# Two-stage attention ahead of two MLPs: the second unit's scores turned ahead of the last batch's transposes

### What does this kernel compute?

```python
def sm_attn(qq, kk, vv):                      # scale = 1 / sqrt(64)
    s = scale * np.matmul(qq, kk.transpose(0, 1, 3, 2))
    s = s - np.max(s, axis=-1, keepdims=True)
    a = np.exp(s)
    a = a / (np.sum(a, axis=-1, keepdims=True) + 1e-09)
    return np.matmul(a, vv)

p_packed = sm_attn(p, k, v)                   # batch 8, 8 heads, 32 queries on 576 keys, width 64
out = sm_attn(q, p_packed, p_packed)          # 576 queries on the 32 packed rows
x = out.transpose(0, 2, 1, 3).reshape(B * S, H * D)      # 4608 x 512
xn = x / np.sqrt(np.mean(x * x, axis=-1, keepdims=True) + 1e-06) * rms_g
g = xn @ w_gate                               # 512 -> 1536, and w_val alike
x = silu(g) * (xn @ w_val) @ w_out            # 1536 -> 512
h = x @ w_in                                  # 512 -> 2048
result = (h * (1.0 / (1.0 + np.exp(-1.702 * h)))) @ w_out2
```

### Which lines change?

On TensorE, in step b, the transposes of unit 1 of batch b - 1 go from ahead of `t1(b + 1, 1)` to behind `turn(b, 1)`, and those of unit 2 from ahead of `s1(b + 2)` to behind it. On ScalarE the copies of `a1` (`front_a1T`, parts 1 and 2) go ahead of the copy of unit 1. On VectorE the subtraction of unit 1, which overwrites that unit of `a2`, gets a wait for the transposes of it.

```diff
@@ scalar, step @@
             back_copy(b, 1)
+            if b + 1 < B:
+                front_a1T(b + 1, 1)
+                front_a1T(b + 1, 2)
             if b >= 1:
                 copy_aT(act, b - 1, 1, ps[T2_BANKS[1]])
             if b == B - 1:
                 scale.split_hi(act, 0, 0)
-            if b + 1 < B:
-                front_a1T(b + 1, 1)
-                front_a1T(b + 1, 2)
             if b >= 1:
                 copy_aT(act, b - 1, 2, ps[T2_BANKS[2]])
@@ vector, back_sub @@
             dve.wait_ge(max2_done, NU * b + j + 1)
+            if j == 1 and b >= 1:
+
+                dve.wait_ge(t2_done, NU * b - NU + 2)
             e = a2[0:n, cs[0]:cs[-1] + 1, :].rearrange("p c (h k) -> p (c h) k", k=NP)
@@ tensor, step @@
             s2(b, 1)
-            if b >= 1:
-                transpose_a2(pe, b - 1, 1, ps[T2_BANKS[1]])
             if b + 1 < B:
                 t1(b + 1, 1)
                 t1_rest()
@@
             turn(b, 1)
             if b >= 1:
-                pe.wait_ge(aT_done, NU * b - NU + 2)
-                transpose_a2(pe, b - 1, 2, ps[T2_BANKS[2]])
+                transpose_a2(pe, b - 1, 1, ps[T2_BANKS[1]])
             if b + 2 < B:
                 pe.wait_ge(a1T_done, 3 * b + 6)
                 s1(b + 2)
+            if b >= 1:
+                pe.wait_ge(aT_done, NU * b - NU + 2)
+                transpose_a2(pe, b - 1, 2, ps[T2_BANKS[2]])
```

### What did one profiled run look like?

One profiled execution on the slowest core, in us unless ns is written; L12 is line 12 of the kernel. 1 busy time (PEld: TensorE's weight loads), 2 busy tenths in 40 slices (PEclk: granted clock), 3 DMA queues, 4 the chain that ended last, 5 costly groups with the idle time before them and its releaser, 6 DMA issues.

```text
span 1571.1 us, 29186 instructions
## 1 busy us (share of the span) xinstructions
PE 1537.3 (98%) x10808; PEld 1357.8 (86%) x10808; DVE 761.3 (48%) x1418; ACT 647.3 (41%) x1362; POOL 614.4 (39%) x629
## 2 busy tenths in 40 slices
PE   6979999999999999999999999999999999999999
PEld 3548889898989889898999989898988898989898
DVE  4774545445454544446444534444534544544343
ACT  4665444444454544444433323333323333323232
POOL 1336434434343434434454434433433433432222
PEclk9989999999999999999999999999999999999999
DMA  9982212212121212112336456547456546544642
GB/s 378 401 311 68 97 54 77 73 56 90 37 96 30 84 53 82 67 63 102 129 136 261 156 231 221 210 163 286 166 202 246 204 169 261 193 195 177 232 182 106
DMA packets 63082, 249.24 MB, mean 159 GB/s; under 512 B 5392, under 2 KB 22800, under 8 KB 46864
## 3 DMA queue, kind: packets, MB, share of 16 engines
q1 hardware_dynamic: 62992, 248.01, 41.9%
HBM read 200.28 MB, written 47.71 MB: 158 GB/s over the span
## 4 chain that ended last, share of the span: by engine, by line
PE 92%; DVE 4%; ACT 2%; issue 1%; DMA 1%; POOL 0%; SPq 0%; DVEq 0%; ACTq 0%
PE ps L1548 25%; PE ps L1526 22%; PE ps L1163 19%; PE ps L1176 18%; PE ps L220 3%; PE ps L129 1%; DVE max L686 1%; PE ps L834 1%; PE ps L845 1%; PE ps L801 0%; DVE sum L724 0%; DVE a L716 0%; PE ps L154 0%; DVE max L713 0%; PE ps L775 0%
## 5 line engine op out<-in xcount | busy, mean ns | idle before, releaser
L1548 PE MATMUL ps<-w_down,h_part 128*128 128x512 f32 x1728 | 428.7, 393 | 0.0
L1365 POOL TENSOR_TENSOR h_part<-c,h_part 128x384 fp32r<-128x384 f32 x192 | 210.2, 1099 | 470.1 <-ACT h_part L1394 470.1
L1526 PE MATMUL ps<-x,w_up 128*128 128x384 f32 x2016 | 383.2, 336 | 0.3 <-issue 0.2
L1548 PEld LDWEIGHTS ps<-w_down,h_part 128*128 128x128 f32 x1728 | 321.5, 188 | 58.3
L1526 PEld LDWEIGHTS ps<-x,w_up 128*128 128x128 f32 x2016 | 357.4, 188 | 16.6 <-issue 1.0
L1163 PEld LDWEIGHTS ps<-h_part,w_rest 128*128 128x128 f32 x2304 | 313.3, 188 | 54.8 <-issue 50.0
L1163 PE MATMUL ps<-h_part,w_rest 128*128 128x288 f32 x2304 | 346.4, 299 | 1.5 <-DVE y_out L1119 1.4
L1176 PE MATMUL ps<-a_part,m_part 128*128 128x288 f32 x2304 | 337.9, 295 | 5.7 <-DVE hid L1127 3.7
L1176 PEld LDWEIGHTS ps<-a_part,m_part 128*128 128x128 f32 x2304 | 315.4, 188 | 10.2 <-DVE hid L1127 5.0
L1046 POOL TENSOR_TENSOR h_part<-hid,h_part 128x288 fp32r<-128x288 f32 x192 | 160.5, 836 | 359.9 <-ACT h_part L1084 359.9
L1127 DVE TENSOR_TENSOR hid<-hid,ps 128x288 f32<-128x288 f32 x192 | 86.4, 450 | 283.0 <-ACT hid L1082 283.0
(11 more groups left out here) (93 smaller groups left out, 955.9 us busy)
## 6 DMA issues: line engine op xcount, KB each, us to landing
w_up<-w2d SPq DMA_DIRECT2D x48, 1792.0 KB, 7.2
w_down<-w2d SPq DMA_DIRECT2D x48, 1024.0 KB, 7.4
w2d<-ring SPq DMA_DIRECT2D x56, 256.0 KB, 2.0
k<-kT SPq DMA_DIRECT2D x8, 1152.0 KB, 11.5
q<-qT SPq DMA_DIRECT2D x8, 1152.0 KB, 11.7
yT<-y_out SPq DMA_DIRECT2D x16, 576.0 KB, 3.0
x_raw<-yT SPq DMA_DIRECT2D x6, 1536.0 KB, 10.4
v<-v SPq DMA_DIRECT2D x8, 1024.0 KB, 12.2
```

The costliest lines, as they stand in the source:

```text
L1365: nc.gpsimd.tensor_tensor(part[:, 1, :], c[:, k, :], part[:, 0, :].bitcast(F32), ALU.subtract).then_inc(h_lo, 1)
L1526: last = nc.tensor.matmul(bank(pair, j), W.tile(pair, j, w, k), xin.x[turn][:, j, x, k, :], start=(k == 0 and q == 0), stop=(k == 1 and q ...
L1548: last = nc.tensor.matmul(ps[:, t, :], h_part[:, pair % 2, k, h, at:at + P], W.down[:, pair % 2, f, w * BANK:w * BANK + BANK], start=(pair ...
```

### What were the times without the change?

| | us |
|---|---|
| median of 3 runs | 1571.76 (1571.1 to 1573.29) |
| profiled execution, its own time | 1572.93 |
| its span | 1571.1 |
| TensorE busy | 1537.3 (98%) |
| VectorE busy | 761.3 (48%) |
| ScalarE busy | 647.3 (41%) |
| GpSimd busy | 614.4 (39%) |

### Faster or slower?

The kernel now needs 0.75% more time.

The changed kernel takes 1584.26 us (median of 4, 1583.64 to 1586.12) against 1572.53 us before: ratio 1.0075, 95% interval 1.0064 to 1.0087. It is slower, near the upper end of the range.

A forecast was written before the change was run, and what follows sets the result against it. In the attention stage no engine is full; one loop through all of them sets each batch's step. Losses of 7.0, 0.8 and nothing (sum 7.8), plus 0.5 for low clock, on 1572.53 us gave 1580.0 us, range 1576.0 to 1584.5.

The forecast's parts named there:

- The main cause: Attention steps: ScalarE's exponential of the first unit starts at about 47.5 instead of 45.80, VectorE's sum about 1.4 us later.
- The gain of the earlier turn: Second unit's turn on TensorE: starts at most 0.3 us earlier, since the copy feeding it ended at 44.41.
- Batches 1 to 5: Attention steps of these batches: each has the whole delay of VectorE's sum, 5 x 1.4 = 7.0 us.
- Batch 6: Attention step without first scores in between, where the second copy no longer hides: about 0.8 us.
- Batch 7: Last batch's attention step: held by VectorE's own work, so it loses nothing.
- The low clock: A few steps whose TensorE clock is low may add something, an estimate of 0.5 us.
- What was held to be free: Behind the attention nothing gives time back, TensorE being 98% busy; the subtraction's new wait on VectorE costs nothing.
- The other side: Full DMA queues set the attention steps' pace, hiding delays; turn saves 0.2 us in six batches: 1570.5; faster by over 0.2%: 4%.

### Why was the prediction right, and where its sum was off?

**The main cause.** ScalarE's exponential of the first unit stands behind the last copy to `aT` in program order. The change puts the transposes that feed this copy behind the first scores on TensorE, so the exponential waits for work that it doesn't need, and VectorE's sum, which stands on the chain of waits of these steps, waits for the exponential: 6.2 us in 5 batches, 0.5 before. With the exponential alone put ahead of that copy, and TensorE's order left as changed, the kernel took 1571.42 us instead of 1584.26: the whole loss was gone. With only the last unit's two transposes put behind the first scores in the kernel before, it took 1582.26 against 1571.92 us. The prediction named this mechanism, and it held. The Trainium skill ("TensorE: Matmul & The Clock Gate", section "Architectural detail") says that ScalarE and VectorE work through their queues strictly first in, first out. The trace agrees: the exponential's input was written at 58.51 us, it started at 60.90, right behind the copy.

**The gain of the earlier turn.** The prediction gave it at most 0.3 us, since the copy of the scores that feeds it was itself only just done. It was 0.26 us (0.32 to 0.06 behind that copy) and reached nothing: with the exponential ahead a step, counted from the start of one batch's `pk` to the next, was 9.84 to 9.87 us in batches 1 to 3, against 9.79 to 9.82 before. In that kernel the sum still waited 0.17 us for the exponential, which stands behind the second unit's copy; and this copy had gone behind the turn. On TensorE the packed values ended 0.15 us before VectorE took them up, against 0.59 before.

**Batches 1 to 5: 5 x 1.4 = 7.0 was forecast**, from the work that now stands between the copy of the scores and the sum. At full clock it was 1.1 us in batches 1 and 3 (10.94 and 10.91 against 9.82 and 9.80). With the waits of both kernels filled, all five steps ran at full clock, and the differences were 1.13, 1.11, 1.13, 0.75 and 0.91, together 5.03 us. The mechanism was right and the size too large: the rows of the timeline overlap (the turn ran from 58.20 to 58.86, the transposes behind it began at 58.69), so that turn, transposes, first scores, transposes and copy took 2.86 us on the chain of waits, not the 3.08 of their sum, and VectorE's sum started 0.55 us after the exponential's start there, not 0.62. The forecast's own numbers give 1.33 us, rounded up to 1.4. In the pair of traces the five steps grew by 5.68 us.

**Batch 6: 0.8 was forecast**, because the second unit's copy no longer hides under the first scores; it grew by 0.98 in the pair of traces, and by 0.75 with the waits of both kernels filled (15.20 against 14.45, granted clock 0.89 and 0.88). A hit as near as this is partly luck: the same code took 13.81 us in one profile and 15.33 in another, at a lower clock.

**Batch 7: "held by VectorE's own work: nothing" was the step that failed.** It grew by 2.63 us. The four transposes now follow the turn, so turn, transposes, copy, transposes and folded weights stand in a row. At the full clock VectorE still covers that (9.75 us with the new order and the exponential moved, 9.76 before, there at a granted clock of 0.65). At the low clock of the changed kernel (0.50) it doesn't: VectorE idled 2.56 us before the folded weights' second chunk. With the four transposes ahead of the turn again in batch 7 alone the step fell from 12.39 to 10.77 us at a clock still low, and the time to 1582.28 us. So about 1.6 of the 2.63 are the order; the other 1.0 goes with the low clock, which set in earlier in the step (the first turn began 3.28 us after the transpose of `pk`, 2.29 before). The 1.3 us forecast too much in batches 1 to 5 and the 2.6 too little here partly cancel: that the sum of 8.3 us (7.0 + 0.8 + 0.5) came within 3.4 of the measured 11.7 owes something to luck.

**The low clock: an estimate of 0.5 was forecast.** In the pair of traces it cost steps 1 to 5 nearly the same on both sides: 2.7 us in one step before (13.55 against 10.88 at full clock), 1.04 + 1.08 + 0.97 = 3.1 in three steps after. The 3.1 are measured against the changed kernel with six transposes of the identity put into TensorE's wait ahead of the transpose of `pk`. That filling took the changed kernel from 1584.26 to 1579.35 us and left its first step at 10.94 us: the 1.1 us of that step are the order's, with the waits filled or not. Over the whole kernel the clock's part of the 11.7 us stays open. With the filling in both kernels the medians lie 6.0 us apart and the profiled executions 9.4; the kernel before, filled, scattered from 1570.61 to 1578.67 us and gained nothing in its median (1573.35), and the low stretches lie elsewhere in each kernel.

**What was held to be free.** That nothing later gives the time back held: behind step 7 the two kernels took 1465.43 and 1464.79 us. So did the price of nothing for VectorE's new wait: the kernel with the exponential ahead has it too, and lost nothing.

**The other side.** The prediction's way to a faster kernel was DMA queues that pace the steps and hide the delay. They were as busy in steps of 10.9 us (share 1.02 to 1.03) as in steps of 9.8 (1.02 to 1.04), but they ran ahead of the longer steps: in step 6 their share fell to 0.71, where it had been 1.02. From 20 us to the end of step 7 both kernels moved about 33.0 MB, an estimate from the GB/s and the length of each step. So full queues didn't set the pace, as no wait for a DMA in TensorE's waits had already said.

### What carries over to other kernels?

Where an engine runs in program order, moving a producer on one engine moves everything that stands behind its consumer on another: look at what comes next in the consumer's queue before moving the producer. Here the place of one call on ScalarE was worth the whole loss (1584.26 us, 1571.42 with it moved), and the earlier turn that the change bought was worth nothing, because its input came from a copy that had only just ended and its result went to an engine that then waited elsewhere. When a stage is a loop through all engines, price a move at full clock, and then once more at the low clock for the stages where that occurs: a row of dependent work that hides at one may not hide at the other.

### What did the runs show of the hardware?

TensorE's clock went with small changes of its waits. In the changed kernel it waited 1.06 us for `pk` ahead of the step of batch 1 and ran the scores in 0.72 us; ahead of the next step it waited 1.56 us and then ran them in 1.21:

```profile
30.88 0.33 PE L830 MATMUL ps<-ident,pk 128*128 128x128 f32 x1 [1.06 <-DVE pk L704]
31.05 0.60 PE L778 MATMUL ps<-ident,a 128*128 128x128 f32 x4
31.70 0.72 PE L837 MATMUL ps<-q,pkT 64*32 64x288 f32 x16
...
41.83 0.33 PE L830 MATMUL ps<-ident,pk 128*128 128x128 f32 x1 [1.56 <-DVE pk L704]
41.99 0.79 PE L778 MATMUL ps<-ident,a 128*128 128x128 f32 x4
42.71 1.21 PE L837 MATMUL ps<-q,pkT 64*32 64x288 f32 x16
```

With six transposes in that wait the step of batch 2 kept a granted clock of 1.00, as it did where the exponential had been moved (step 9.85 us). In the three kernels with the longer waits and no filling (changed, changed with the old order in batch 7, first scores moved alone) it was 0.86. The code alone doesn't settle it: step 5 ran at 0.87 in the changed kernel and at 1.00 in the one that differs only in batch 7. The Trainium skill ("TensorE: Matmul & The Clock Gate", Part 1) says that the clock has two levels, 1.2 and 2.4 GHz, and that activity releases the higher; the trace agrees on the levels, with a granted clock of 0.50 over step 7 of the changed kernel and 1.00 over its step 1, and the four 128x128 transposes of a turn taking 1.11 us in the one and 0.66 in the other. The total time of most kernels repeats well even so: 10 executions with the exponential ahead lay between 1570.63 and 1573.40 us, 4 of the changed kernel between 1583.64 and 1586.12; but 7 of the kernel before with the filling spread from 1570.61 to 1578.67.
